# Attention stage of a fused attention and MLP kernel: VectorE normalises before the row maximum, the spread matmul stands behind the scores, and two constants change place in the load queue

## The chip, the cores and the metric

The kernel runs on one core of one Trainium2 chip. The metric is the device time of one execution in microseconds (us), and lower is better. The engines are named as in the profile: PE is TensorE's matmul, PEld its weight load, DVE is VectorE, ACT is ScalarE, POOL is GpSimd, SP is SyncE, which here only issues DMA transfers.

## The reference

The reference computes an attention over 4 batches, 8 heads, 576 tokens and a head size of 64, and then two mixing layers with an MLP each.

```python
scores = scale * np.matmul(q, k.transpose(0, 1, 3, 2))
# heads 0 to 3: mask_local = (rel >= 0) & (rel < 32)
# heads 4 to 7: mask_strided = (rel >= 0) & (pos % 32 equal)
scores = np.where(masks[None, :, :, :], scores, -1000000000.0)
scores = scores - np.max(scores, axis=-1, keepdims=True)
attn = np.exp(scores)
attn = attn / (np.sum(attn, axis=-1, keepdims=True) + 1e-09)
x = np.matmul(attn, v)                 # then heads side by side: (4, 576, 512)
h = xt @ U @ V                         # along the tokens, rank 32
u = x + h.transpose(0, 2, 1)
x = u + np.maximum(u @ w_ch1, 0.0) @ w_ch2
# second layer: the real part of a 2-D FFT in place of U and V, a layer norm, another MLP
```

## The kernel before

The program has two parts. The first is the attention with the low-rank mixing (some 204 us). The second is both MLPs with the Fourier mixing beside them (from 204 us to the end); the change touches nothing in it.

**The steps.** The attention of one batch is cut into 11 steps: steps 0 to 5 are tiles of 96 queries of the four local heads (a window of 128 keys), steps 6 to 9 are tiles of 126 rows of the four strided heads (tokens of one residue stand side by side), and step 10 is the last one, with 72 rows. The steps of all four batches follow each other without a gap, and behind batch 3 come five steps that only finish its work. Each engine has its own program in which the order is written out by hand, and semaphores tie them together.

**TensorE, `pe_step`.** In step n it computes the scores of tile n (`scores`: two matmuls add the mask, four multiply q with k, into one of two PSUM tiles `pair_bank`), turns the probabilities of tile n-2 (`probs_turned`, L1067), multiplies those of tile n-3 with v (`weighted`, L1079, into `o_bank`; column 65 of v is 1, so that it also gives the row sum), and turns the normalised rows of tile n-5 (`x_turned`, L1089). `weighted` may write `o_bank` only when the tile before has been normalised (`s_xn`), since there is one such bank. `scores(n)` waits until ScalarE has read the scores of tile n-2 (`s_probs`).

**The mixing.** With u as weights, `project` (L1105) adds up xn over the tiles of the local heads (in steps 9 and 10) and of the strided heads (in step 4 of the next batch). `mix_split` brings the sum to SBUF in two parts (`s_g`, `s_mix`). `spread` (L1121) multiplies it with the second factor, eight times a batch (steps 0 to 3 and 5 to 8 of the next one); each result lies in the one bank `mix_bank` until VectorE has added it to x (`add_u`, `s_u`), so `spread(i)` waits for `add_u(i-1)`, and `add_u(i)` for `spread(i)` (`s_h`).

**VectorE, `dve_step`.** In step n it takes the row maximum of the new scores (`row_max`, L737), scales it (`shift`, L746), and normalises the tile n-4 that `weighted` made in TensorE's step before: `row_sums` (L712), `inverses` (L718), `norm` (L728).

**ScalarE, `act_step`.** In step n it copies the turned probabilities of tile n-2 (`take_probs`, L489), computes the four exponents of tile n (`exponents`, L498, which waits for `s_nmax`) and copies the turned rows of tile n-5 (`take_xt`).

**Loads.** SP issues all loads of q, k, v and of the constants from one queue, in the order of the program. Batch 1's loads stand behind the constants of the mixing: `v3raw` (the second factor, in three copies below each other), and `ux` (the first factor, `u_loc_sb` and `u_str_sb`). `mix_constants` (L695 to L701) on VectorE prepares `v3` from `v3raw`. It waits until all five of these transfers have landed (`s_const2`), and stands behind step 2 of batch 0. The first `project` (step 9 of batch 0) waits for the same five, the first `spread` (step 0 of batch 1) for `v3`.

Of the kernel before, what the change touches and what calls it, by code (L numbers as in the profile page):

```python
# [13 lines left out]
TT = 96  # L14
# [7 lines left out]
NQ = NL + NS  # L22
# [74 lines left out]
def program(nc, q_loc, k_loc, v_loc, q_str, k_str, v_str, u_loc, u_str, v_mix,  # L97
# [13 lines left out]
    with ctx:  # L111
# [146 lines left out]
        def _(sp):  # L258

            srcs = [(q_loc, k_loc, v_loc), (q_str, k_str, v_str)]  # L260
            def load_qk(b, h):
                if b >= 2:
                    sp.wait_ge(s_scores, NQ * (b - 2) + (NQ if h else NL))
                sp.dma_start(q_sb[h][b % 2][:], srcs[h][0][b]).then_inc(s_qk[h][b % 2], 16)
                sp.dma_start(k_sb[h][b % 2][:], srcs[h][1][b]).then_inc(s_qk[h][b % 2], 16)

            def load_v(b, h):
                if b >= 2:
                    sp.wait_ge(s_o, NQ * (b - 2) + (NQ if h else NL))
                sp.dma_start(vx[h][b % 2][:, :, :, 0:DH].rearrange("p t h d -> p (t h) d"),  # L270
                             srcs[h][2][b]).then_inc(s_v[h][b % 2], 16)
# [97 lines left out]
            load_first()  # L369
            load_v(0, 0)  # L370
            load_qk(0, 1)
            load_v(0, 1)
            for g in range(3):
                sp.dma_start(v3raw[RANK * g:RANK * g + RANK, :], v_mix).then_inc(s_const2, 16)
            sp.dma_start(ux[0][0:TT], u_loc).then_inc(s_const2, 16)
            sp.dma_start(ux[1][:], u_str).then_inc(s_const2, 16)
            for b in range(1, BATCH):
                for h in range(2):
                    load_qk(b, h)
# [301 lines left out]
        def _(dve):  # L681
# [27 lines left out]
            def row_sums(m, mb):  # L709
                g, r = NQ * mb + m, rows_of(m)  # L710
                dve.wait_ge(s_o, g + 1)
                nc.vector.tensor_scalar(rsum[0:r, g % 2, :], o_tile(m)[:, :, DH], 1e-9, None,  # L712
                                        ALU.add).then_inc(s_norm, 1)

            def inverses(m, mb):
                g, r = NQ * mb + m, rows_of(m)
                dve.wait_ge(s_norm, 2 * g + 1)
                nc.vector.reciprocal(rinv[0:r, g % 2, :], rsum[0:r, g % 2, :]).then_inc(s_norm, 1)  # L718

            def norm(m, mb):  # L720

                g, r, h = NQ * mb + m, rows_of(m), int(m >= NL)
                dve.wait_ge(s_norm, 2 * g + 2)
                if m in (0, NL) and mb:
                    dve.wait_ge(s_g, 2 * mb - 1 + h)
                if g >= NQ:
                    dve.wait_ge(s_xt, g - NQ + 1)
                nc.vector.tensor_tensor(xn[h][0:r, m - NL * h, :, :], o_tile(m)[:, :, 0:DH],  # L728
                                        rinv[0:r, g % 2, :].unsqueeze(2).to_broadcast([r, HG, DH]),
                                        ALU.mult).then_inc(s_xn, 1)  # L730
# [42 lines left out]
            def dve_step(n, b, cur, prev):  # L773

                done = (n - 4, b) if n >= 4 and cur else ((n - 4 + NQ, b - 1) if n < 4 and prev else None)
                if prev and n in (0, 5):
                    mix_split(b - 1, n // 5)
                if done:
                    row_sums(*done)
                if cur:  # L780
                    row_max(n, b)
                if done:
                    inverses(*done)
                if cur:
                    shift(n, b)
                if done:
                    norm(*done)
                if prev and n < 4:
                    add_u(b - 1, n)
                if prev and 5 <= n < 9:  # L790
                    add_u(b - 1, n - 1)

            for b in range(BATCH):
                for n in range(NQ):
                    dve_step(n, b, True, b > 0)
                    if b == 0 and n == 2:
                        mix_constants()


# [234 lines left out]
        def _(pe):  # L1034
# [4 lines left out]
            def scores(n, b):  # L1039
                g, r, k, h = NQ * b + n, rows_of(n), keys_of(n), int(n >= NL)  # L1040
                dst = pair_bank[g % 2]
                if g >= 2:
                    pe.wait_ge(s_probs, g - 1)
                if g == 0:
                    pe.wait_ge(s_first, 32)
                elif g == 2 or n == NL or (n == 0 and b):
                    pe.wait_ge(s_qk[h][b % 2], 32 * (b // 2 + 1))
                if h:
                    kind, q0, k0 = 2, SROWS * (n - NL), SROWS * (n - NL)
                else:  # L1050
                    kind, q0, k0 = int(n > 0), TT * n, TT * n
                for a in range(2):
                    mm(dst[0:r, a, 0:2 * k], eye_b[:, 0:r], mask[:, kind, :, 0:k], start=True, stop=False)
                for slot in range(2):
                    for a in range(2):
                        rows = slice(DH * a, DH * a + DH)
                        ins = mm(dst[0:r, a, k * slot:k * slot + k], q_sb[h][b % 2][rows, slot, q0:q0 + r],
                                 k_sb[h][b % 2][rows, slot, k0:k0 + k], start=False, stop=(slot == 1))
                ins.then_inc(s_scores, 1)
# [51 lines left out]
            def spread(mb, i):  # L1111

                c = i // 2
                if i % CT == 0:
                    pe.wait_ge(s_mix, 2 * mb + c // 2 + 1)
                    if mb == 0 and i == 0:
                        pe.wait_ge(s_prep, 10)
                else:
                    pe.wait_ge(s_u, CH * mb + i)
                a = i % 2  # L1120
                mm(mix_bank[:, 0:HALF], mix[:, P * (c % 2):P * (c % 2) + P],  # L1121
                   v3[:, HALF * a:HALF * a + HALF], start=True, stop=True).then_inc(s_h, 1)

            def pe_step(n, b, cur, prev):
                def at(lag):
                    if n >= lag:
                        return (n - lag, b) if cur else None
                    return (n - lag + NQ, b - 1) if prev else None

                if cur:  # L1130
                    scores(n, b)
                for lag, stage in ((2, probs_turned), (3, weighted), (5, x_turned)):
                    if at(lag):
                        stage(*at(lag))
                if prev and n < 4:
                    spread(b - 1, n)
                if prev and n == 4:
                    project(b - 1, 1, range(NL, NQ))
                if prev and 5 <= n < 9:
                    spread(b - 1, n - 1)  # L1140
                if cur and n == 9:
                    project(b, 0, range(4))
                if cur and n == 10:
                    project(b, 0, range(4, NL))
# [275 lines left out]
```

## Time and profile before

| | us |
|---|---|
| median of 3 runs | 1081.46 |
| lowest, highest | 1080.73, 1083.02 |
| the profiled execution, its own time | 1080.81 |
| its span, first to last instruction | 1079.0 |
| PE busy | 1019.2 (94%) |
| DVE busy | 414.3 (38%) |
| ACT busy | 302.5 (28%) |
| mean granted TensorE clock | 0.974 of full |

A row of the timeline gives the start, the duration, the engine, the line, what it writes and reads, and in brackets how long the engine sat idle before it and what ended that. Ends of matmuls are modelled and overlap the next start. A granted clock of 1.00 is 2.4 GHz, 0.50 is 1.2 GHz.

### The profile page before, as it was taken

The page shows a single profiled execution, that of the slowest core. Times are in us where ns is not written, and L with a number is a line of the kernel's source. Part 1 is how long each engine was busy: PE and PEld are TensorE (multiplying, and loading weights), DVE is VectorE, ACT ScalarE, POOL GpSimd, SP SyncE. Part 2 cuts the span into 40 slices and gives each one's busy share as a digit, 9 for nine tenths or more (in the row PEclk, how much of TensorE's full clock was granted, in tenths as well). Part 3 has the DMA queues.
Part 4 walks back from the last instruction along what each step waited for, and adds up shares of the span by engine and source line. Part 5 has one row for each costly group of instructions (what it writes and reads, how often), then busy time and mean ns, then how long its engine had stood idle before and what let it go on. Part 6 is the DMA issues. An engine that isn't in the chain of part 4 may idle for free. (4 is left out here: it accounts for less than half of the span.)

```text
span 1079.0 us, 14596 instructions
## 1 busy us (share of the span) xinstructions
PE 1019.2 (94%) x5736; PEld 907.0 (84%) x5736; DVE 414.3 (38%) x944; ACT 302.5 (28%) x724; POOL 69.6 (6%) x96
## 2 busy tenths in 40 slices
PE   5977777899999999999999989999999999999998
PEld 3756665789999999999999979989999999998997
DVE  2244444542222143335464782645422442212221
ACT  2355554331122233222132251321311321111110
POOL 0000000000000000003131230422000000000000
PEclk8599999799999999999999999999999999999999
DMA  9533200211111255204333462233213531022200
GB/s 251 145 82 105 65 1 1 69 48 74 74 74 47 66 173 170 88 23 110 103 118 127 149 205 71 88 133 118 92 55 127 166 128 59 30 88 88 88 30 30
DMA packets 67222, 101.42 MB, mean 94 GB/s; under 512 B 27185, under 2 KB 34737, under 8 KB 67154
## 3 DMA queue, kind: packets, MB, share of 16 engines
q1 hardware_dynamic: 63666, 90.77, 26.1%
q0 software_dynamic: 3200, 9.45, 3.0%
q8 instruction: 46, 0.75, 0.3%
q10 hardware_dynamic: 288, 0.26, 0.1%
q14 instruction: 22, 0.18, 0.1%
HBM read 67.43 MB, written 33.03 MB: 93 GB/s over the span
## 5 line engine op out<-in xcount | busy, mean ns | idle before, releaser
L810 DVE SCALAR_TENSOR_TENSOR hl<-pair_bank,hh 128x384 fp32r<-128x384 f32 x192 | 106.9, 557 | 519.2 <-ACT hh L545 519.2
L545 ACT ACTIVATE hh<-pair_bank 128x384 fp32r<-128x384 f32 x192 | 94.3, 491 | 629.6 <-PE pair_bank L1170 629.5
L1168 PE MATMUL pair_bank<-uh,w1h 128*128 128x384 f32 x768 | 260.3, 339 | 1.4 <-DVE ul L805 1.4
L1170 PE MATMUL pair_bank<-uh,w1l 128*128 128x384 f32 x768 | 259.5, 338 | 0.0
L1169 PE MATMUL pair_bank<-ul,w1h 128*128 128x384 f32 x768 | 258.5, 337 | 0.0
L1168 PEld LDWEIGHTS pair_bank<-uh,w1h 128*128 128x128 f32 x768 | 145.0, 189 | 8.8 <-DVE ul L805 1.7
L1186 PE MATMUL pair_bank<-w2h,hl 128*128 128x512 f32 x384 | 152.2, 396 | 0.0
L1184 PE MATMUL pair_bank<-w2h,hh 128*128 128x512 f32 x384 | 151.6, 395 | 0.0
L1185 PE MATMUL pair_bank<-w2l,hh 128*128 128x512 f32 x384 | 151.4, 394 | 0.0
L1169 PEld LDWEIGHTS pair_bank<-ul,w1h 128*128 128x128 f32 x768 | 144.7, 188 | 6.8
L1170 PEld LDWEIGHTS pair_bank<-uh,w1l 128*128 128x128 f32 x768 | 144.5, 188 | 0.0
L1186 PEld LDWEIGHTS pair_bank<-w2h,hl 128*128 128x128 f32 x384 | 72.0, 187 | 15.6
L1184 PEld LDWEIGHTS pair_bank<-w2h,hh 128*128 128x128 f32 x384 | 72.2, 188 | 9.1 <-DVE hl L810 0.2
L1185 PEld LDWEIGHTS pair_bank<-w2l,hh 128*128 128x128 f32 x384 | 72.1, 188 | 8.9
L1185 PE MATMUL bank<-w2l,hh 128*128 128x512 f32 x192 | 75.6, 394 | 0.0
L1186 PE MATMUL bank<-w2h,hl 128*128 128x512 f32 x192 | 75.4, 393 | 0.0
L1184 PE MATMUL bank<-w2h,hh 128*128 128x512 f32 x192 | 74.8, 389 | 0.0
L498 ACT ACTIVATE probs<-pair_bank,nmax 96x128 f32<-96x128 f32 (+2 forms) x176 | 49.0, 361 | 16.6 <-DVE nmax L746 16.6
L1079 PE MATMUL bank<-v_loc,probs_t 128*96 128x65 f32 x192 | 24.0, 275 | 29.7 <-DVE xn_loc L728 25.2
L1079 PEld LDWEIGHTS bank<-v_loc,probs_t 128*96 128x96 f32 x192 | 21.1, 187 | 34.1 <-ACT probs_t L489 19.6
L1185 PEld LDWEIGHTS bank<-w2l,hh 128*128 128x128 f32 x192 | 36.0, 188 | 8.9
L1184 PEld LDWEIGHTS bank<-w2h,hh 128*128 128x128 f32 x192 | 36.1, 188 | 8.1
(114 smaller groups left out, 1042.0 us busy)
## 6 DMA issues: line engine op xcount, KB each, us to landing
wraw<-w SPq DMA_DIRECT2D x64, 256.0 KB, 3.2
half<-res SPq DMA_DIRECT2D x36, 256.0 KB, 2.1
res<-half SPq DMA_DIRECT2D x12, 768.0 KB, 5.8
u_in<-un_t SPq DMA_DIRECT2D x12, 768.0 KB, 5.3
u_t<-acts SPq DMA_DIRECT2D x4, 1152.0 KB, 5.1
u_in<-u_t SPq DMA_DIRECT2D x6, 768.0 KB, 5.7
mixed<-res SPq DMA_DIRECT2D x18, 256.0 KB, 2.4
x<-mixed POOLq DMA_DIRECT2D x24, 192.0 KB, 5.8
```

The source lines that it names most:

```text
L498: ins = nc.scalar.activation(probs[0:r, g % 4, k * i:k * i + k], pair_bank[g % 2][0:r, i // 2, k * (i % 2):k * (i % 2) + k], ACT.Exp, bias ...
L545: nc.scalar.activation(hh[:, s % 2, :], hid_bank[s % 2][:, 0:GT], ACT.Relu).then_inc(s_hh, 1)
L810: nc.vector.scalar_tensor_tensor(hl[:, s % 2, :], hid_bank[s % 2][:, 0:GT], 0.0, hh[:, s % 2, :].bitcast(f32), ALU.max, ALU.subtract).then ...
L1079: ins = mm(o_bank[0:r, VC * i:VC * i + VC], probs_t[0:k, g % 2, r * i:r * i + r], vx[h][mb % 2][0:k, m - NL * h, i, :], start=True, stop=True)
L1168: mm(dst, w1h[:, f, c, :], uh[i][:, c, :], start=(c == 0), stop=False)
L1169: mm(dst, w1h[:, f, c, :], ul[i][:, c, :], start=False, stop=False)
L1170: ins = mm(dst, w1l[:, f, c, :], uh[i][:, c, :], start=False, stop=(c == CT - 1))
L1184: mm(out_bank[t][:], hh[:, s % 2, part], w2h[:, f, :], start=(f == 0), stop=False)
L1185: mm(out_bank[t][:], hh[:, s % 2, part], w2l[:, f, :], start=False, stop=False)
L1186: mm(out_bank[t][:], hl[:, s % 2, part], w2h[:, f, :], start=False, stop=(f == FP - 1)).then_inc(s_used, 1)
```

## The change

Three things are moved; no instruction is added or taken away.

1. In `dve_step` the normalisation of the finished tile (`row_sums`, `inverses`, `norm`) stands first, ahead of `mix_split`, `row_max` and `shift`. Before, its three instructions lay between and behind those.
2. In `pe_step` the spreads of steps 1 to 3 and 6 to 8 stand right behind the scores; those of steps 0 and 5 stay behind `x_turned`.
3. The two transfers of `ux` are issued ahead of batch 0's strided v, the three of `v3raw` behind it; and `mix_constants` stands behind step 10 of batch 0, no longer behind step 2.

```diff
             load_qk(0, 1)
+            sp.dma_start(ux[0][0:TT], u_loc).then_inc(s_const2, 16)
+            sp.dma_start(ux[1][:], u_str).then_inc(s_const2, 16)
             load_v(0, 1)
             for g in range(3):
                 sp.dma_start(v3raw[RANK * g:RANK * g + RANK, :], v_mix).then_inc(s_const2, 16)
-            sp.dma_start(ux[0][0:TT], u_loc).then_inc(s_const2, 16)
-            sp.dma_start(ux[1][:], u_str).then_inc(s_const2, 16)
...
                 done = (n - 4, b) if n >= 4 and cur else ((n - 4 + NQ, b - 1) if n < 4 and prev else None)
+                if done:
+                    row_sums(*done)
+                    inverses(*done)
+                    norm(*done)
                 if prev and n in (0, 5):
                     mix_split(b - 1, n // 5)
-                if done:
-                    row_sums(*done)
                 if cur:
                     row_max(n, b)
-                if done:
-                    inverses(*done)
-                if cur:
                     shift(n, b)
-                if done:
-                    norm(*done)
...
-                    if b == 0 and n == 2:
+                    if b == 0 and n == NQ - 1:
                         mix_constants()
...
                 if cur:
                     scores(n, b)
+                if prev and 1 <= n < 4:
+                    spread(b - 1, n)
+                if prev and 6 <= n < 9:
+                    spread(b - 1, n - 1)
                 for lag, stage in ((2, probs_turned), (3, weighted), (5, x_turned)):
                     if at(lag):
                         stage(*at(lag))
-                if prev and n < 4:
-                    spread(b - 1, n)
+                if prev and n in (0, 5):
+                    spread(b - 1, n - n // 5)
                 if prev and n == 4:
                     project(b - 1, 1, range(NL, NQ))
-                if prev and 5 <= n < 9:
-                    spread(b - 1, n - 1)
```

VectorE in steps 3 and 4 of batch 0. `v_87<-v3raw` are the two instructions of `mix_constants`, `rmax` and `nmax` the maximum, `rsum`, `rinv` and `xn_loc` the normalisation. Before:

```order
L737 TENSOR_REDUCE rmax<-pair_bank 96x4
L746 TENSOR_SCALAR nmax<-rmax 96x4
L697 CAST v_87<-v3raw 96x576
L700 TENSOR_TENSOR v_87<-v3raw,v_87 32x576
L737 TENSOR_REDUCE rmax<-pair_bank 96x4
L746 TENSOR_SCALAR nmax<-rmax 96x4
L712 TENSOR_SCALAR rsum<-bank 96x4
L737 TENSOR_REDUCE rmax<-pair_bank 96x4
L718 RECIPROCAL rinv<-rsum 96x4
L746 TENSOR_SCALAR nmax<-rmax 96x4
L728 TENSOR_TENSOR xn_loc<-bank,rinv 96x256
```

Now, VectorE at the same place:

```order
L737 TENSOR_REDUCE rmax<-pair_bank 96x4
L746 TENSOR_SCALAR nmax<-rmax 96x4
L737 TENSOR_REDUCE rmax<-pair_bank 96x4
L746 TENSOR_SCALAR nmax<-rmax 96x4
L712 TENSOR_SCALAR rsum<-bank 96x4
L718 RECIPROCAL rinv<-rsum 96x4
L728 TENSOR_TENSOR xn_loc<-bank,rinv 96x256
L737 TENSOR_REDUCE rmax<-pair_bank 96x4
L746 TENSOR_SCALAR nmax<-rmax 96x4
```

The two instructions that wait for the constants have left this place (they now stand behind the maximum of step 10), and the three of the normalisation stand together ahead of the maximum.

TensorE in step 7 of batch 1: scores, the turned probabilities, `weighted`, the turned rows, and the spread (`v_87,mix`). Before:

```order
L1057 MATMUL pair_bank<-k_str_71,q_str_70 126x126 x4
L1067 MATMUL bank<-ident,probs 128x96 [waits s_pt_sb,s_probs]
L1067 MATMUL bank<-ident,probs 128x96 x3
L1079 MATMUL bank<-v_loc_73,probs_t 96x65 [waits s_xn,s_pt_sb]
L1079 MATMUL bank<-v_loc_73,probs_t 96x65 x3
L1089 MATMUL bank<-ident,xn_loc 128x96 [waits s_xt_sb,s_xn]
L1089 MATMUL bank<-ident,xn_loc 128x96
L1121 MATMUL bank<-v_87,mix 128x288 [waits s_u]
```

Now, TensorE in the same step:

```order
L1054 MATMUL pair_bank<-k_str_71,q_str_70 126x126 x4
L1118 MATMUL bank<-v_87,mix 128x288 [waits s_u]
L1064 MATMUL bank<-ident,probs 128x96 [waits s_pt_sb,s_probs]
L1064 MATMUL bank<-ident,probs 128x96 x3
L1076 MATMUL bank<-v_loc_73,probs_t 96x65 [waits s_xn,s_pt_sb]
L1076 MATMUL bank<-v_loc_73,probs_t 96x65 x3
L1086 MATMUL bank<-ident,xn_loc 128x96 [waits s_xt_sb,s_xn]
L1086 MATMUL bank<-ident,xn_loc 128x96
```

The spread has moved from the end of the step to right behind the scores, ahead of the two groups that wait for ScalarE and VectorE.

## Rows read from the trace of the kernel before

**Rows 1.** The page's head: the span and TensorE's busy time.
```profile
span 1079.0 us, 14596 instructions
PE 1019.2 (94%) x5736; PEld 907.0 (84%) x5736; DVE 414.3 (38%) x944; ACT 302.5 (28%) x724; POOL 69.6 (6%) x96
```

**Rows 2.** Busy time by stretch: length, PE, PEld, DVE, ACT, POOL, granted clock, DMA.
```profile
6.20:14.10 7.90, 6.71 (x71) 4.88 (x70) 2.56 (x6) 4.10 (x14) 0.00 (x0) 1.00 1.14 310
14.10:24.50 10.40, 0.24 (x3) 0.05 (x1) 3.25 (x9) 1.26 (x5) 0.00 (x0) 0.61 1.07 268
24.50:53.90 29.40, 26.84 (x138) 21.28 (x138) 7.04 (x26) 10.64 (x35) 0.00 (x0) 0.50 0.60 150
57.60:186.70 129.10, 98.02 (x884) 78.37 (x882) 59.70 (x213) 66.33 (x198) 0.00 (x0) 1.00 0.17 48
186.70:190.50 3.80, 2.30 (x20) 1.89 (x18) 1.83 (x6) 0.94 (x2) 0.00 (x0) 1.00 0.00 0
190.50:203.90 13.40, 9.78 (x38) 7.52 (x38) 6.12 (x20) 5.41 (x13) 0.00 (x0) 0.50 0.08 21
...
300.00:1079.00 779.00, 771.84 (x4059) 702.17 (x4057) 299.30 (x591) 185.85 (x400) 69.36 (x92) 1.00 0.30 98
```

**Rows 3.** Timeline of the start, PE and DVE (start, duration, engine, line, idle before).
```profile
10.75 0.39 PE L1053 MATMUL pair_bank<-mask,eye_b 128*96 128x256 bf16 x2
...
12.86 0.38 PE L1053 MATMUL pair_bank<-mask,eye_b 128*96 128x256 bf16 x2
...
21.04 0.46 DVE L697 CAST v<-v3raw 96x576 fp32r<-96x576 f32 x1 [9.67 <-DMA u_str_sb<-u_str]
...
24.55 1.51 PE L1079 MATMUL bank<-v_loc,probs_t 128*96 128x65 f32 x8 [10.21 <-DVE xn_loc L728]
...
57.68 0.38 PE L1053 MATMUL pair_bank<-mask,eye_b 128*96 128x256 bf16 x2
```

**Rows 4.** Busy time as in rows 2: steps 6 to 10 of batch 1, then one whole batch.
```profile
81.24:100.70 19.46, 15.30 (x137) 12.32 (x136) 8.27 (x31) 9.75 (x31) 0.00 (x0) 1.00 0.41 116
100.70:143.71 43.01, 32.66 (x295) 26.12 (x294) 19.90 (x71) 22.11 (x66) 0.00 (x0) 1.00 0.18 52
```

**Rows 5.** What PE waited for from 57.68 to 186.74 us: total, times, longest.
```profile
PE bank L1079 <- DVE xn_loc L728: 17.1, 18, 1.2
PE bank L1079 <- DVE xn_str L728: 12.1, 12, 1.1
```

**Rows 6.** Timeline of step 7 of batch 1, three engines.
```profile
84.70 0.38 PE L1053 MATMUL pair_bank<-mask,eye_b 128*126 128x252 bf16 x2
...
85.76 0.68 DVE L737 TENSOR_REDUCE rmax<-pair_bank 126x4 f32<-126x504 f32 x1 [0.28 <-PE pair_bank L1057]
...
86.68 1.14 ACT L498 ACTIVATE probs<-pair_bank,nmax 126x126 f32<-126x126 f32 x4
...
87.12 0.86 PE L1079 MATMUL bank<-v_loc,probs_t 128*96 128x65 f32 x8 [0.93 <-DVE xn_loc L728]
...
87.94 0.38 PE L1121 MATMUL bank<-v,mix 96*128 96x288 f32 x1
...
88.16 0.38 PE L1053 MATMUL pair_bank<-mask,eye_b 128*126 128x252 bf16 x2
...
88.36 0.46 DVE L765 TENSOR_TENSOR acts<-bank,xt_str 128x288 f32<-128x288 f32 x1 [1.38 <-PE bank L1121]
```

**Rows 7.** Timeline of the five closing steps, DVE and PE.
```profile
190.65 0.15 DVE L712 TENSOR_SCALAR rsum<-bank 126x4 f32<-126x4 f32 x1
...
191.05 0.42 DVE L728 TENSOR_TENSOR xn_str<-bank,rinv 126x256 f32<-126x256 f32 x1
```
```profile
188.82 1.06 PE L1079 MATMUL bank<-v_str,probs_t 126*126 126x65 f32 x8 [1.49 <-DVE xn_str L728]
```

**Rows 8.** The DMA issues of v3raw and v_str: duration ns min/median/max; then v_str's landing.
```profile
L374 SPq DMA_DIRECT2D v3raw<-v_mix x3: 421/423/4893, 10.7 to 16.1; - x3
```
```profile
DMA to landing us min/median/max: 5.0/6.5/9.0
```

## The prediction

> **What bounds the kernel now.** I read the page's head first: TensorE is busy for 1019.2 of a span of 1079.0 us [rows 1], so at most some 60 us can come from its idle time, and only TensorE's clock could give more. The table by stretch says where: from 300 us on PE is busy for 771.84 of 779.00 us at full clock, and the change does not reach there. What can move lies before 204 us, in three stretches [rows 2]. At the start PE stands still from 14.1 to 24.5 us. After it, the granted clock is 0.50 (1.2 GHz) until 53.9 us. From 57.6 to 186.7 us the clock is 1.00, but PE is busy for 98.02 of 129.10 us only.
>
> **The stall at the start.** The timeline shows a DVE instruction that waited 9.67 us for the last of the five constants, and then PE's `weighted(1)`, which waited 10.21 us for xn [rows 3]. DVE takes its instructions in order, so the maxima of tile 3 and 4 and the first normalisation all stood behind `mix_constants`.
>
> **The waits in the steps.** In batches 1 to 3 PE waits at one place alone, ahead of `weighted`: 129.10 - 98.02 = 31.1 us [rows 2] in 33 steps, 17.1 + 12.1 = 29.2 of them for xn [rows 5]. One step shows why [rows 6]: masks at 84.70, DVE's maximum at 85.76 when the scores are done, and behind it the rest of the normalisation, so that `weighted` starts at 87.12 after 0.93 us idle. DVE had been free of work for 0.28 us before the maximum, while the tile to normalise lay ready.
>
> **Constants and their preparation.** Without the wait, PE goes on at 12.86 us into step 4. What it has to do until step 0 of batch 1 I take from steps at full clock. Steps 6 to 10 of batch 1 kept PE busy for 15.30 us [rows 4]; batch 0 has no spread there (steps 6 to 8), and one is 88.16 - 87.94 = 0.22 us [rows 6], so 15.30 - 0.66 = 14.6. Step 3 took 12.86 - 10.75 = 2.11 us [rows 3]; step 4 is the same work, step 5 has two more matmuls, for which I add 0.15: 2.1 + 2.3 = 4.4. Together 19.0 us, so step 0 of batch 1 starts at 31.9 and not at 57.68 [rows 3]: **25.8 us less**. Some 10 of these are the stall, the rest is slow clock and waits. This holds if PE does not stand still again. Before, the clock fell only when PE had stood still, and in the 7.90 us ahead of it, with 1.2 us idle in them, it was 1.00 [rows 2].
>
> What is late next: batch 0's strided v and the constants. v3raw's first issue was held for 4.89 us (10.7 to 15.6) [rows 8], and v's issue may now be held in that way; add the longest landing of v_str, 9.0 us [rows 8], and it is there at 24.6 at the latest. Earliest is the order of before: all seven transfers had landed at 21.04 [rows 3], and the bytes ahead of that point are the same. PE wants v_str in step 9. A step without spread is 3.46 - 0.93 - 0.22 = 2.3 us of work [rows 6], so step 9 starts at 12.86 + 4.4 + 3 x 2.3 = 24.2, reaches `weighted` 1.5 us later, at 25.7, and wants the constants after that. So both ends of the bound fit, the late one by 1.1 us. Were it to miss, PE would lose the difference and perhaps the clock. Batch 1's q and k stand behind the same bytes as before and are wanted at 31.9, over 10 us after 21.04. `mix_constants` itself costs DVE the 0.46 us of its cast [rows 3] and a subtraction that is at most twice as long, some 1.3 us, now ahead of the normalisation in step 0 of batch 1; step 10 leaves DVE some 1.7 us, so I take 0.
>
> **Normalising first.** The three instructions take 191.05 - 190.65 + 0.42 = 0.82 us from the first's start to the last's end [rows 7]. `weighted(n-4)` ends about 0.15 us before the masks of step n. Counted from those masks: xn is there at 0.8, and scores end at 1.06 [rows 6], so the maximum is not delayed. PE comes to `weighted` at 87.12 - 0.93 - 84.70 = 1.5 us, with the spread ahead of it 1.7. Wait: none. The cost is the cover it needs: 0.82 us must fit ahead of 1.06; where a late `add_u` or `mix_split` stands before it, the maximum slips, and the exponents with it. DVE's whole load is 19.90 us a batch against PE's 32.66 [rows 4], ACT's is 22.1.
>
> **Spread behind the scores.** It adds 0.22 us ahead of `weighted` and takes it from the step's end, so nothing for PE. It lets `add_u(n)` run right after `shift`: before, DVE waited 1.38 us for it [rows 6], and that wait stood ahead of the next normalisation. The new wait is PE's, for `add_u(n-1)`, with `probs_turned` and `weighted` queued behind it. In a step of 2.5 us DVE does maximum, shift and add from 1.06 to 2.5, so the add is done when the next step starts, 0.9 us before the spread asks. After steps 0 and 5, whose spread comes last, `add_u` ends some 0.7 us into the next step and xn is there at 1.5 against 1.6: no room. `mix_split` (two instructions of 256 columns as the 0.42 us of the normalisation [rows 7], so 0.9 us) lies between the normalisation and the end of the scores. I allow 0.5 us in all for these six places. Bounds: 0 and the wait of today, 31.1.
>
> ScalarE: its exponents begin at 2.2 and end at 3.4; `scores(n+2)` asks for them at 5.0.
>
> Sum for batches 1 to 3: 31.1 - 0.5 = **30.6 us less**, that is PE's 32.7 us for each batch of 43.0.
>
> **The closing steps.** From 186.7 to 203.9 us PE has less to hide behind; it was idle for 1.5 + 3.6 = 5.1 us [rows 2]. The first wait, 1.49 us for xn behind `mix_split`, goes [rows 7]. The others turn into waits for `add_u`, for the next normalisation and for ScalarE's casts; step by step I get 3.3 us idle where there were 5.1, so 1.8 less. The clock matters more: it is 0.50 from 190.5 on, over 9.78 us of PE's work [rows 2]; at full clock about half of that, some 4.7 us, would go. Bounds are 1.8 (the same clock) and 6.5 (full clock throughout). I take 4.5, since PE idles less but still has two gaps ahead of the project. **4.5 us less.**
>
> Total 25.8 + 30.6 + 4.5 = 60.9 us. The profiled execution took 1080.81 with its span of 1079.0, so 1019.9; against the median of 1081.46 it is 1020.6. I forecast 1020.5. The second part starts earlier and follows rigidly, as PE bounds it.
>
> **Rivals.**
>
> *Waits that remain, 16%.* The compressed step has less slack: if each of the 40 steps left keeps 0.45 us (half of today's) because DVE's latencies between engines add up, 18 us come back: 1038. For it speaks the margin of 0.1 us behind steps 0 and 5; against it that DVE is busy for 61% of the new step.
>
> *The clock falls once in batch 0, 12%.* v_str or the constants land after 25.8, PE stands still, and the clock goes to 0.50 as at 16 us before. The slow steps cost 26.84 - 14.5 = 12 us at most, below: with the stall some 1033. The Trainium skill, in "DMA: Bandwidth & Descriptors", Specifications, asks for pieces of at least 512 B for full rate, and v's rows are 256 B; by that v_str would be the slow one. The landing of 9.0 us at most [rows 8] covers it already.
>
> *The maximum becomes the bound, 6%.* DVE now waits for `weighted` before it takes a maximum. If that closes a loop, the steps stay at 43.0 us a batch and only start and end gain: 1081 - 26 - 2 = 1053.
>
> *The clock never holds, 3%, slower than before.* PE runs gaps of a fraction of a us at each step. If the granted clock went to 0.50 for batches 1 to 3, PE's work would take 1.85 times as long (the 26.84 us of the slow stretch [rows 2] are step 4 from `weighted` on to step 9, by the sum above 14.5 at full clock): 3 x 32.7 x 1.85 = 181 against 129 now, 52 more, and batch 0 would give some 11 only: about 1122. It decides from the point where more than two of the three batches run slow. The rows speak against it: with 24% idle the clock was 1.00 from 57.6 to 186.7 us [rows 2]. The Trainium skill, in "TensorE: Matmul & The Clock Gate", section "A second HAM failure mode: psum-queue depth-cycling", tells of a kernel whose short idles between groups made the clock swing between the levels; by that rule this rival would hold, and the trace does not agree for these steps.
>
> *No effect, 1%*: within 0.2%, if something outside the trace sets the start.
>
> **How the numbers follow.** The forecast has 62%, with a range of its own of 1015 to 1027 (tail at either bound, 0 to 6 us of small waits). To leave out no more than 2 in 10 the range takes in the first two rivals: 1014 to 1038. Faster by over 0.2% (about what a measurement of this kernel can tell from no change) 0.96, same 0.01, slower 0.03.
>
> **What would show it.** In the new profile: no PE wait over 1.5 us between 7 and 32 us, clock 1.00 there, step 0 of batch 1 near 32 us; batches of about 33 us; PE's waits ahead of `weighted` under 3 us in all from there to the closing steps; the second part's first matmul near 143 us. Wrong would be: a wait for v_str or `s_const2` in step 9; waits of PE's spread for `add_u`; idle ahead of `scores` for ScalarE; DVE's maximum long after the scores end.

## The result and the profile after

| | before | after |
|---|---|---|
| median, us | 1082.24 (4 runs) | 1013.63 (4 runs: 1010.36 to 1015.38) |
| the profiled execution | 1080.81 | 1010.36 |
| its span | 1079.0 | 1008.5 |

The ratio is 0.9364, with a 95% interval of 0.9333 to 0.9394. The forecast was 1020.5, the range 1014 to 1038: the sign and the places were right, the gain of 68.6 us in the medians is 7.7 more than the 60.9 of the sum, and the time lies 0.4 us below the range. The profiled execution after is the fastest of its four, so in the two traces the gain is 70.5 us. The ratios leave out the slow executions, that is single times above 1092 us of the kernel before and one of 1074.14 of the variant without the normalisation (expectations below mention them).

The page's head after, against [rows 1]:

```profile
span 1008.5 us, 14596 instructions
PE 994.5 (99%) x5736; PEld 893.0 (89%) x5736; DVE 421.7 (42%) x944; ACT 297.7 (30%) x724; POOL 69.1 (7%) x96
```

The span fell by 70.5 us. PE's idle time fell by 45.8 only, from 59.8 to 14.0; its busy time fell by 24.7, for the same 5736 matmuls. Part of that is slow clock that is gone; another part is what the prediction left out.

Busy time by stretch after (length, PE, PEld, DVE, ACT, POOL, granted clock, DMA), against [rows 2]. Step 0 of batch 1 starts at 30.54, the closing steps at 122.86, the second part at 134.80:

```profile
6.20:14.10 7.90, 6.65 (x72) 4.96 (x72) 4.51 (x12) 5.11 (x18) 0.00 (x0) 1.00 1.14 312
14.10:24.50 10.40, 10.40 (x117) 8.92 (x116) 7.73 (x26) 8.68 (x29) 0.00 (x0) 1.00 1.17 281
24.50:30.54 6.04, 6.04 (x50) 5.14 (x50) 3.64 (x11) 3.54 (x13) 0.00 (x0) 1.00 1.08 283
30.54:122.86 92.32, 92.32 (x884) 78.14 (x882) 66.21 (x214) 61.78 (x198) 0.00 (x0) 1.00 0.38 101
122.86:130.00 7.14, 5.12 (x45) 4.36 (x43) 5.07 (x18) 3.52 (x8) 0.00 (x0) 1.00 0.00 0
130.00:134.80 4.80, 3.98 (x15) 2.70 (x13) 2.19 (x5) 2.88 (x7) 0.00 (x0) 0.64 0.22 58
```

The stretch in which PE stood still [rows 2] is now full. Batches 1 to 3 take 92.32 us with no idle time at all, where they took 129.06. And the same 884 matmuls are busy for 92.32 us, not for 97.98 as before. The kernel before, from step 0 of batch 1 to the closing steps, and then the closing steps:

```profile
57.68:186.74 129.06, 97.98 (x884) 78.38 (x883) 59.70 (x213) 66.33 (x198) 0.00 (x0) 1.00 0.17 48
186.74:203.85 17.11, 11.99 (x57) 9.35 (x56) 7.95 (x25) 6.34 (x14) 0.00 (x0) 0.61 0.06 16
```

What PE waited for after, from 7 to 122.86 us (total, times, longest), the whole list, against [rows 5]:

```profile
PE pair_bank L1050 <- ACT probs L498: 1.2, 1, 1.2
```

The one wait that is left comes ahead of the masks at 9.41 us and was there before. All 33 waits ahead of `weighted` are gone, and none took their place.

One step after, step 7 of batch 1 (start, duration, engine, line), against [rows 6]:

```profile
49.37 0.38 PE L1050 MATMUL pair_bank<-mask,eye_b 128*126 128x252 bf16 x2
49.50 0.15 DVE L712 TENSOR_SCALAR rsum<-bank 96x4 f32<-96x4 f32 x1
...
49.89 0.42 DVE L728 TENSOR_TENSOR xn_loc<-bank,rinv 96x256 f32<-96x256 f32 x1
...
50.32 0.40 PE L1118 MATMUL bank<-v,mix 96*128 96x288 f32 x1
50.44 0.68 DVE L737 TENSOR_REDUCE rmax<-pair_bank 126x4 f32<-126x504 f32 x1
...
50.56 0.49 PE L1064 MATMUL bank<-ident,probs 96*128 96x96 f32 x4
...
50.89 0.82 PE L1076 MATMUL bank<-v_loc,probs_t 128*96 128x65 f32 x8
...
51.23 0.46 DVE L765 TENSOR_TENSOR acts<-bank,xt_str 128x288 f32<-128x288 f32 x1
```

The normalisation ends at 50.31, the maximum starts 1.07 us after the masks as before, the add runs 0.9 us after the spread and not after a wait. `weighted` starts at 50.89, 0.33 us after the turned group, while that group's record still runs until 51.05. The step takes 51.71 - 49.37 = 2.34 us, where the forecast had 2.53.

By part, from the starts of the parts in the two traces:

| | before | after | less | forecast |
|---|---|---|---|---|
| start, to step 0 of batch 1 | 57.68 | 30.54 | 27.1 | 25.8 |
| batches 1 to 3 | 129.06 | 92.32 | 36.7 | 30.6 |
| closing steps | 17.11 | 11.94 | 5.2 | 4.5 |
| second part, to the end of the span | 875.15 | 873.7 | 1.4 | 0 |

The closing steps after, PE:

```profile
125.19 0.40 PE L1118 MATMUL bank<-v,mix 96*128 96x288 f32 x1 [0.55 <-DVE acts L765]
...
126.02 1.06 PE L1076 MATMUL bank<-v_str,probs_t 126*126 126x65 f32 x8 [0.18 <-DVE xn_str L728]
...
128.09 0.70 PE L1076 MATMUL bank<-v_str,probs_t 72*72 72x65 f32 x8 [0.66 <-DVE xn_str L728]
...
129.79 0.41 PE L1086 MATMUL bank<-ident,xn_str 126*128 126x126 f32 x2 [0.63 <-ACT xt_str L481]
131.02 0.47 PE L1086 MATMUL bank<-ident,xn_str 72*128 72x72 f32 x2 [0.82 <-ACT xt_str L481]
131.28 3.87 PE L1102 MATMUL bank<-xn_str,u_str_sb 126*96 126x256 f32 x10
```

The first wait of before, 1.49 us [rows 7], is gone, the spread waits 0.55 us for the add, and the gaps left sum to 2.84. The clock falls behind them, and the project takes 3.87 us; in a batch it takes 2.35.

### The profile page after: what moved, and what is told of

It is laid out like the page before. It is cut to its first block, busy times and chain, and to the rows that moved or that the text cites. A ratio compares the mean times of both kernels' runs of the same rounds, so it can differ in the third digit from the quotient of the medians.

```text
span 1008.5 us, 14596 instructions
## 1 busy us (share of the span) xinstructions
PE 994.5 (99%) x5736; PEld 893.0 (89%) x5736; DVE 421.7 (42%) x944; ACT 297.7 (30%) x724; POOL 69.1 (7%) x96
## 4 chain that ended last, share of the span: by engine, by line
PE 93%; DVE 2%; DMA 1%; issue 1%; ACT 1%; POOL 1%; SPq 0%; POOLq 0%; ACTq 0%; DVEq 0%
PE pair_bank L1169 13%; PE pair_bank L1167 13%; PE pair_bank L1168 13%; PE pair_bank L1185 8%; PE pair_bank L1184 8%; PE pair_bank L1183 8%; PE bank L1184 4%; PE bank L1185 4%; PE bank L1183 4%; PE bank L1076 3%; PE pair_bank L1054 3%; PE bank L1230 2%; PE bank L1102 2%; PE bank L1064 2%; PE bank L1247 1%
## 5 line engine op out<-in xcount | busy, mean ns | idle before, releaser
L1185 PEld LDWEIGHTS bank<-w2h,hl 128*128 128x128 f32 x192 | 36.0, 188 | 7.8
L802 DVE TENSOR_TENSOR ul<-u_in,uh 128x384 fp32r<-128x384 f32 x72 | 41.5, 577 | 0.0
```

The lines of the kernel that those rows point to most:

```text
L802: nc.vector.tensor_tensor(low, src, high.bitcast(f32), ALU.subtract).then_inc(s_ul, 1)
L1185: mm(out_bank[t][:], hl[:, s % 2, part], w2h[:, f, :], start=False, stop=(f == FP - 1)).then_inc(s_used, 1)
```

## The experiments

Two theories stood for the 7 us by which the gain exceeded the forecast. **D**: a wait costs more than the idle time that the profile shows for it, since a PE that waits has to let the group of matmuls ahead run out, and one that goes on covers that end with the next group. **S**: idle time shown is the whole price, and the rest came from elsewhere. A third, **C**, came with the first runs: that a PE which idles in the steps loses the clock in some executions.

**The normalisation alone**, on the kernel before:

```diff
                 if done:
                     row_sums(*done)
+                    inverses(*done)
+                    norm(*done)
+                if prev and n in (0, 5):
+                    mix_split(b - 1, n // 5)
                 if cur:
                     row_max(n, b)
-                if done:
-                    inverses(*done)
-                if cur:
                     shift(n, b)
-                if done:
-                    norm(*done)
```

> The kernel before with the normalisation moved ahead of the maximum alone. Theory D (each wait that goes gives the idle time that the profile shows for it and, beside it, about 0.17 us: the end of the matmul group ahead, which a PE that waits has to let run out and a PE that goes on covers with the next group): the steps of batches 1 to 3 fall from 3.46 to about 2.5 us, a batch from 43.0 to 32 or 33, the stall at the start and the slow clock behind it stay; 1040 +- 6 in all. Rival S (a wait is worth the idle shown and no more; what came beyond the forecast came from the start, the closing steps or the second part): the batches stop at 32.7 and PE's busy time in them stays at 98 us; about 1047.

Measured: 1034.6 us (1032.58 to 1039.6), ratio 0.956 (0.948 to 0.964). One batch of it:

```profile
79.12:111.66 32.54, 31.91 (x296) 26.01 (x294) 21.60 (x72) 21.13 (x66) 0.00 (x0) 1.00 0.27 79
```

The batch falls from 43.01 [rows 4] to 32.54, already below PE's busy time of before (32.66), on which S counts. PE's busy time fell to 31.91. It also lost 11.1 us at the start: step 0 of batch 1 came at 46.58. Behind the stall PE was never idle from 24.0 on, and the mean clock from there to 46.58 was 0.69, where it had been 0.50 to 53.9 before. The low clock did not end at once when the waits were gone; for the first 12 us of unbroken work it stayed:

```profile
24.00:36.00 12.00, 12.00 (x76) 10.27 (x75) 4.82 (x15) 5.67 (x20) 0.00 (x0) 0.50 1.14 295
```

**The spread alone**, on the kernel before:

```diff
                 if cur:
                     scores(n, b)
+                if prev and 1 <= n < 4:
+                    spread(b - 1, n)
+                if prev and 6 <= n < 9:
+                    spread(b - 1, n - 1)
...
-                if prev and n < 4:
-                    spread(b - 1, n)
+                if prev and n in (0, 5):
+                    spread(b - 1, n - n // 5)
```

> The kernel before with the spreads behind the scores alone. The wait for the normalisation behind the maximum stays: xn comes 2.35 us after the masks, weighted and x_turned follow it, so a step with a spread takes 3.24 us and not 3.46. Both theories: 24 spreads less 6, each 0.22 us, so 4 to 5 us less, 1077. If the spread was what delayed DVE (its wait of 1.38 us ahead of the add), the step falls by more: under 1065.

Measured: 1082.64 us, ratio 0.9989 (0.9944 to 1.0035): no difference that can be told, and the interval reaches from some 6 us less to 4 us more. A batch at full clock is 42.13 us, 0.9 less than before, so 2.7 in three, where 4 to 5 had been expected. Here stands the trace's surprise, batches 1, 2 and 3 of one execution:

```profile
57.76:99.89 42.13, 32.90 (x295) 26.39 (x294) 19.90 (x71) 21.77 (x66) 0.00 (x0) 1.00 0.34 93
99.89:149.88 49.99, 43.28 (x296) 34.29 (x295) 19.99 (x71) 21.77 (x66) 0.00 (x0) 0.76 0.16 45
149.88:192.01 42.13, 32.88 (x296) 26.39 (x294) 19.90 (x71) 21.78 (x66) 0.00 (x0) 1.00 0.00 1
```

The same work took 7.9 us more in the second of them, at a clock of 0.76. The prediction had taken the clock of 1.00 in the trace of before as a rule for these steps.

**The constants alone**, both the load order and the place of `mix_constants`, on the kernel before:

```diff
+            sp.dma_start(ux[0][0:TT], u_loc).then_inc(s_const2, 16)
+            sp.dma_start(ux[1][:], u_str).then_inc(s_const2, 16)
             load_v(0, 1)
...
-                    if b == 0 and n == 2:
+                    if b == 0 and n == NQ - 1:
                         mix_constants()
```

> The kernel before with the load order and the place of mix_constants changed alone. The stall of 10.2 us and the slow clock until 54 us go, the waits in the steps stay. Step 0 of batch 1 starts at 19.0 + 12.86 + 7 waits of 0.9 = 38 us (theory D: 37, S: 38) and not at 57.68; batches as before, 43.0 us; 1062 +- 3. If the constants land late, a stall in step 9 instead and over 1070.

Measured: 1064.81 us (1061.73 to 1074.13), ratio 0.985 (0.975 to 0.995). Step 0 of batch 1 came at 38.87, 18.8 us earlier than before; the batch at full clock was 43.02. Two of its three batches ran at clocks of 0.82 and 0.77 in the profiled execution, the longest of the four, and took 48.3 and 51.3 us.

**The change without the normalisation:** the diff of the first experiment taken back from the changed kernel.

> The changed kernel with the normalisation put back behind the maximum, the other two parts kept. Both theories: PE waits again ahead of weighted in each step, some 0.7 us with the spread ahead of it, 0.9 without. D: a batch takes its 30.8 us and 11 times (idle shown + 0.17), about 41; the time is 1013 + 37 + 7 + 3 = 1056 to 1060. S: a batch takes 30.8 and the idle shown alone, about 39; 1050. PE's busy time in a batch tells them apart: 32.6 under D, 30.8 under S.

Measured: 1059.41 us (1055.03 to 1063.57), ratio 0.977 (0.967 to 0.987), so the normalisation is worth some 46 to 48 us beside the other two parts. A batch at full clock:

```profile
85.79:127.92 42.13, 32.87 (x296) 26.36 (x294) 19.99 (x71) 21.73 (x66) 0.00 (x0) 1.00 0.18 52
```

It lasts 11.4 us longer than the changed kernel's 30.77; 9.3 are idle, and 2.1 are busy time that the same work did not have. D named 41 and 32.6, S 39 and 30.8: D holds, with 0.19 us for each of 11 waits. Another batch of the same execution took 47.43 us, at a clock of 0.82.

**The changed kernel, again**, on one chip with the next three:

> The changed kernel itself, beside the next three on one chip. The single times of the kernel before spread from 1076 to 1111 in the last call, and three traces of kernels that keep the waits show a batch of 47 to 51 us in which the granted clock is 0.76 to 0.82, where the clean batch is 42 to 43. Theory C (PE idle a quarter of the time in these steps lets the clock fall in some executions; a PE without waits never does): all times of this kernel within 1009 to 1017, the rest of its spread from the closing steps. Rival (the chip varies by itself): its times spread like those of before, by 20 us or more.

Measured: 1011.77 us (1009.31 to 1014.08) beside a median of 1085.14 before, ratio 0.9335 (0.9297 to 0.9373). Its six executions lie within 4.8 us. The eleven of the kernel before lie between 1076.63 and 1091.50, with a mean clock of 0.979 in the shortest and 0.959 in the longest.

**The change without the spread:** the diff of the second experiment taken back from the changed kernel.

> The changed kernel with the spreads put back at the end of the steps. The normalisation alone brought a batch to 32.54 us, the changed kernel has 30.77: a batch of 32.5, so 3 x 1.77 = 5.3 us more, and some 1 to 2 in the closing steps: 1019 to 1021 beside 1013 of the changed kernel. If the order of the spread matters only together with the place of the normalisation in another way, no difference.

Measured: 1019.36 us (1018.15 to 1021.79), ratio 0.9407 (0.9369 to 0.9445). A batch is 32.53 us as expected:

```profile
63.19:95.72 32.53, 31.91 (x296) 26.01 (x295) 21.58 (x72) 21.08 (x66) 0.00 (x0) 1.00 0.27 80
```

The three batches are 5.3 us longer than the changed kernel's, and the closing steps take 14.22 us against 12.58. So the spread is worth 7.6 us beside the normalisation; without it the times show nothing and the trace some 2.7 us in the batches (the second experiment). A reading that fits the rows, not tested by itself: while xn comes late, a spread ahead of `weighted` fills a wait only in part; with xn early, what counts is that VectorE need not wait for the spread before its next normalisation.

**The change without the load order:**

```diff
-            sp.dma_start(ux[0][0:TT], u_loc).then_inc(s_const2, 16)
-            sp.dma_start(ux[1][:], u_str).then_inc(s_const2, 16)
             load_v(0, 1)
             for g in range(3):
                 sp.dma_start(v3raw[RANK * g:RANK * g + RANK, :], v_mix).then_inc(s_const2, 16)
+            sp.dma_start(ux[0][0:TT], u_loc).then_inc(s_const2, 16)
+            sp.dma_start(ux[1][:], u_str).then_inc(s_const2, 16)
```

> The changed kernel with the load order of before; mix_constants stays behind step 10. All five constants landed at 21.0 us before, the first that wants them is the project at 25.8, mix_constants at 28.9; strided v lands earlier than now. So no difference: within 2 us of the changed kernel, step 0 of batch 1 at 30.5. If the load order matters, PE waits in step 9 or later.

Measured: 1013.2 us (1008.72 to 1014.28), ratio 0.9338 (0.9296 to 0.9381), the changed kernel's own. Step 0 of batch 1 at 30.75, no new wait. The load order is worth nothing that can be told here; the place of `mix_constants` is what ended the stall. It was not put back by itself, but with the normalisation alone step 0 of batch 1 came at 46.58, 15.8 us later than here.

**Matmuls in the gaps of the closing steps**, in the changed kernel:

```diff
+            FILL_AT, FILL = {2: 3, 3: 5, 4: 5}, {2: 2, 3: 2, 4: 3}
...
                 for lag, stage in ((2, probs_turned), (3, weighted), (5, x_turned)):
+                    if not cur and lag == FILL_AT.get(n):
+                        for _ in range(FILL[n]):
+                            mm(bank[0], warm[:, 0:P], warm[:], start=True, stop=True)
                     if at(lag):
```

> The changed kernel with seven matmuls of a zero tile in the closing steps, where PE waits (two ahead of the last weighted, two and three ahead of the last turned rows), each about 0.22 us at full clock; their results are never read. If the low clock there (0.64 from 130.0 to 134.8 in the profile, the project at 3.87 us where 2.35 is full clock) comes of these gaps, the clock stays at 1.00, closing steps take about 10.4 us and not 11.9, and the median falls by 1.5 to 3, with less spread. If not, the fillers cost up to 0.5 us.

Measured: 1009.69 us (1008.33 to 1011.43), ratio 0.9315 (0.9278 to 0.9352). Its closing steps, and after them those of the changed kernel on the same chip:

```profile
123.23:133.70 10.47, 9.10 (x63) 6.63 (x63) 7.27 (x23) 6.39 (x14) 0.00 (x0) 1.00 0.10 27
```
```profile
123.23:135.81 12.58, 9.78 (x57) 7.40 (x56) 7.27 (x22) 6.50 (x14) 0.00 (x0) 0.77 0.08 22
```

The clock stays at 1.00 and the steps take 2.1 us less, which is also the difference of the medians (1.5 us less than the 11.94 of the trace after above). But the two ratios' intervals overlap, so the gain is shown by the traces and not by the times. The median of this version is the lowest of all.

**One more wait in each step**, in the changed kernel:

```diff
-                pe.wait_ge(s_pt_sb, g + 1)
+                pe.wait_ge(s_pt_sb, min(g + 2, NQ * BATCH))
```

> The changed kernel with one more wait: weighted of tile n-3 waits for ScalarE's copy of the probabilities that were turned just ahead of it, which it does not need. In the profile of the changed kernel that copy ends 0.78 us after weighted could start, while the end of the turned group's record is 0.17 to 0.22 us behind that start. So in each step 0.78 us of time and 0.56 to 0.6 of idle shown. Theory D: 40 steps x 0.78 = 31, some 1043; a clean batch 39 us with PE busy for 32.6 of them. Rival S (idle shown is the whole price): PE busy stays at 30.8, a batch is 37 and the time 1035.

Measured: 1048.89 us (1048.02 to 1049.33), ratio 0.9693 (0.9661 to 0.9725). One batch:

```profile
77.66:117.46 39.80, 33.14 (x296) 26.37 (x295) 22.26 (x71) 21.83 (x66) 0.00 (x0) 1.00 0.19 56
```

And one of its waits, ahead of `weighted`:

```profile
84.39 0.38 PE L1050 MATMUL pair_bank<-mask,eye_b 128*96 128x256 bf16 x2
...
85.56 0.49 PE L1064 MATMUL bank<-ident,probs 96*128 96x96 f32 x4
86.62 0.73 PE L1076 MATMUL bank<-v_str,probs_t 72*72 72x65 f32 x8 [0.57 <-ACT probs_t L489]
```

A wait that has nothing to do with the normalisation or with VectorE costs 9.03 us a batch, of which 6.66 are shown as idle and 2.37 as busy time of the same matmuls. D had named a batch of 39 with 32.6 busy, S one of 37 with 30.8. In the row the turned group starts at 85.56 and its record ends at 86.05, 0.57 before `weighted`; without a wait `weighted` starts 0.33 us behind such a group (50.56 to 50.89 in the changed kernel's step), so 1.06 - 0.33 = 0.73 us are lost where 0.57 are shown. The profile models the ends of matmuls, so what is measured is the price of the wait; that the part above the idle time is the end of the group ahead is the reading that fits the rows. The time is 6 us above D's 1043: the wait cost 0.82 us a step in the batches and not 0.78, and the start and the closing steps lost 10.3 us.

This run bears on C too. PE idles 6.66 us of each batch, and yet all three batches ran at a clock of 1.00, and the four executions lie within 1.3 us of each other, with mean clocks of 0.993 to 0.995. So idle time in every step does not bring the clock down each time.

**The normalisation's last instruction twice**, in the changed kernel:

```diff
...
-                nc.vector.tensor_tensor(xn[h][0:r, m - NL * h, :, :], o_tile(m)[:, :, 0:DH],
-                                        rinv[0:r, g % 2, :].unsqueeze(2).to_broadcast([r, HG, DH]),
-                                        ALU.mult).then_inc(s_xn, 1)
+                for sem_of in (s_again, s_xn):
+                    nc.vector.tensor_tensor(xn[h][0:r, m - NL * h, :, :], o_tile(m)[:, :, 0:DH],
+                                            rinv[0:r, g % 2, :].unsqueeze(2).to_broadcast([r, HG, DH]),
+                                            ALU.mult).then_inc(sem_of, 1)
+                    if sem_of is s_again:
+                        dve.wait_ge(s_again, g + 1)
```

> The changed kernel with the last instruction of the normalisation issued twice, the second after the first has ended: 0.45 us more ahead of each maximum on VectorE. VectorE's step then takes 0.82 + 0.45 + 0.71 + 0.20 + 0.40 to 0.60 = 2.6 to 2.8 us where PE's takes 2.34. If the cover is as thin as that, VectorE bounds the eight steps with a spread and a batch takes 33 to 34 us: 1019 to 1023. If VectorE's share of 72% of a batch is the measure, there is room: under 1015.

Measured: 1021.1 us (1020.2 to 1023.43), ratio 0.943. A batch takes 32.15 us, 1.4 more than the 30.77, with PE idle for 0.76. The expectation's 33 to 34 was too high, since most steps did not grow. Step 1 of batch 2, from its masks to those of step 2, here and then in the changed kernel:

```profile
66.48 0.38 PE L1053 MATMUL pair_bank<-mask,eye_b 128*96 128x256 bf16 x2
69.60 0.38 PE L1053 MATMUL pair_bank<-mask,eye_b 128*96 128x256 bf16 x2
```
```profile
63.90 0.38 PE L1050 MATMUL pair_bank<-mask,eye_b 128*96 128x256 bf16 x2
66.57 0.38 PE L1050 MATMUL pair_bank<-mask,eye_b 128*96 128x256 bf16 x2
```

That is 3.12 us against 2.67, and step 6 takes 2.86 against 2.41: steps 1 and 6, behind those with `mix_split` and the late spread, lose all of the 0.45 us. Step 4 loses 0.24, and the other eight 0.24 together. So the cover is gone in two steps of eleven and nearly enough in the others, though VectorE is busy for 72% of a batch of the changed kernel.

**The change without the normalisation, again**, on another chip:

> The changed kernel with the normalisation put back behind the maximum, as before, on the same chip as the kernel with the filled waits. Theory C: times from 1053 up to 1070, with the mean granted clock lower where the time is longer; three of the four executions of the last call were above 1058.

Measured: a median of 1059.21 us, ratio 0.979 (0.975 to 0.983); beside the one of 1074.14 the executions took 1055.47 to 1065.47, with a mean clock from 0.995 down to 0.979. Its three batches in the profiled execution:

```profile
38.11:80.24 42.13, 32.88 (x295) 26.38 (x294) 19.90 (x71) 21.77 (x66) 0.00 (x0) 1.00 0.44 117
80.24:122.36 42.12, 32.88 (x296) 26.36 (x294) 19.98 (x71) 21.78 (x66) 0.00 (x0) 1.00 0.19 54
122.36:174.31 51.95, 45.25 (x295) 35.87 (x294) 19.90 (x71) 21.78 (x66) 0.00 (x0) 0.73 0.01 1
```

**The same kernel with its waits filled**, on yet another chip. The matmuls of zeros go to the bank of the turned rows, so PE first waits until ScalarE has read it:

```diff
                 for lag, stage in ((2, probs_turned), (3, weighted), (5, x_turned)):
+                    if lag == 3 and cur and (b or n > 5):
+                        pe.wait_ge(s_xt_sb, NQ * b + n - 5)
+                        for _ in range(2):
+                            mm(xt_bank[:], warm[:, 0:P], warm[:], start=True, stop=True)
                     if at(lag):
```

> The changed kernel with the normalisation put back behind the maximum, so that PE waits in each step, and two matmuls of 512 columns of zeros placed into that wait, from step 6 of batch 0 on (their results are never read). They take 0.43 us and the wait with its tail is 0.9 to 1.0 us, so the path is not longer. Without them this kernel took 1055.0 to 1074.1 in ten executions, with a mean clock of 0.968 to 0.995, and in two of its profiles a batch of 47 or 52 us had a clock of 0.82 or 0.73. Theory C (PE idle a fifth to a quarter of the time lets the clock fall in some executions): the clock is 1.00 through all batches, no execution above 1058 of the fast level (closing steps apart), mean clock 0.992 or more in all. Rival (the clock falls for another cause): the spread stays, clocks of 0.98 and below among six executions.

Measured: 1057.2 us, all six executions between 1056.81 and 1057.56, with a mean clock of 0.992 or 0.993, ratio 0.9759 (0.9722 to 0.9796). One batch:

```profile
80.20:122.40 42.20, 37.73 (x318) 27.90 (x316) 20.00 (x71) 21.71 (x66) 0.00 (x0) 1.00 0.18 53
```

PE does more work, its batches are as long as without the filling (42.2 us against 42.1), and the spread of 10 us and more has shrunk to 0.8. That is what theory C foretold, but it is not proof. Without the filling three executions of ten had a mean clock below 0.99, so six without a fall could also come by chance, about once in eight times (0.7 to the sixth power); and the unfilled kernel did not run on this chip, where the kernel before still spread from 1076.17 to 1087.79. The run also shows that with the clock held the waits keep the time at 1057, so the gain of the changed kernel is not a gain of clock in the batches.

## Why the prediction was right or wrong, point by point

- **The stall at the start: right.** The two instructions of `mix_constants` stood ahead of the maximum; moved, the stall is gone and the clock stays at 1.00. Forecast 31.9 for step 0 of batch 1, measured 30.54. Of the 1.4 us between them, 0.9 lie in steps 6 to 10, which the sum took from steps with a wait each, so for the reason of the next point but one. The rest lies in steps 3 to 5: the step of 2.11 us that they were taken from took 1.96 after.
- **v_str and the constants late: did not come.** The bound of 24.6 us was on the right side; PE never waited for them. The issue of v was not held, as the bound had allowed for: it went out at 10.93 us, and no v_str took longer than 9.0 to land. The load order, to which the prediction gave no gain, shows none. The rival of the clock falling in batch 0 fell with it.
- **The waits in the steps: the mechanism right, the term mis-sized, and this is the step that failed.** The prediction took the idle time of the 33 steps, 31.1 us, as the most that the going of the waits would give, and PE's 32.7 us for each batch as the floor; it says that "only TensorE's clock could give more". At the same full clock a batch takes 30.77. The busy time of before holds, at each wait, the end of the group ahead, which a PE that goes on covers with the next group: 97.98 - 92.32 = 5.7 us in 33 steps, 0.17 each. The extra wait shows the same at another semaphore, with 2.37 us in 11 steps. The term measured 36.7 us and not 30.6, and the upper bound "the wait of today, 31.1" was no bound. By how little the time left the range is chance, since the ten executions of the changed kernel lie on both sides of 1014; the 5.7 us are not.
- **The allowance of 0.5 us for the steps with `mix_split` and the late spread: not needed.** There is no wait in batches 1 to 3. But the prediction's "no room" behind steps 0 and 5 was right: with 0.45 us more on VectorE the steps that follow them each lost the whole 0.45.
- **The spread: half right.** It costs PE nothing and frees the add, as told. What it is worth (1.77 us a batch beside the normalisation) was not priced apart.
- **The closing steps: right in kind.** 5.2 us less against 4.5; gaps of 2.84 us against a forecast of 3.3, and the clock fell once more, for less of the work (0.64 over 4.8 us). How much of it falls differs by execution: the same closing steps took 12.58 us in the second trace of the changed kernel, which is 4.5 less than the 17.11 of before.
- **The second part follows rigidly: right within 1.4 us.** No row ties these to the change. They lie all but wholly in one stretch in which the execution of before had a lower clock and did fewer matmuls. Before, and then the same stretch after, 69.05 us earlier:

```profile
643.85:663.85 20.00, 18.31 (x100) 16.99 (x99) 6.86 (x13) 3.54 (x9) 0.00 (x0) 0.91 0.36 120
```
```profile
574.80:594.80 20.00, 18.30 (x107) 16.97 (x106) 6.86 (x13) 3.71 (x10) 0.00 (x0) 1.00 0.35 120
```

  In the profiled executions of all the variants, none of which touches it, the second part took 872.8 to 878.8 us.
- **The rivals.** Waits that remain, and the maximum as the bound, did not come. "The clock never holds" did not come either, but its evidence was read too firmly: in three kernels that keep the waits, profiled executions show batches at 0.73 to 0.82. And that before "the clock fell only when PE had stood still" is not what its own rows show: from 190.5 us the clock was 0.50, and in the 3.80 us ahead PE had been busy for 2.30, with no wait longer than 1.49 [rows 2, rows 7]. The Trainium skill's warning, in "TensorE: Matmul & The Clock Gate", section "A second HAM failure mode: psum-queue depth-cycling", that short idles between groups of matmuls make the clock swing, was set aside as "the trace does not agree". In some executions of the variants with such waits the clock did swing; the change takes those idles away, so that the rule spoke for it and not against it.

## What to carry to other kernels

The floor of this TensorE stage was not its busy time: each wait added to that busy time the end of the group ahead, some 0.17 to 0.22 us, so the price of a wait is the step with it less the same work back to back (two groups' starts, taken from a place where PE does not wait). A trace is one execution: where PE idles a little in every step, ask for the spread of the times and the granted clock of each before reading a full clock as a rule. And on an in-order engine, put the short work for which another engine waits ahead of the work whose input comes later, and a preparation whose consumer is far away behind the last thing that somebody waits for.

## What the runs showed that had not been expected

- The same batch of work took 42.13 us at a clock of 1.00 and 49.99 or 51.95 at a mean of 0.76 or 0.73, in kernels in which PE is idle for 9.2 us of a batch, and in some executions only.
- With two matmuls of zeros in each wait, of no use to the result, six executions lay within 0.8 us of each other, and seven in the closing gaps kept the clock at 1.00 and made the closing steps 2.1 us shorter.
- A change of order that cannot be told from nothing alone (the spread, ratio 0.9989) is worth 7.6 us beside another (1019.36 against 1011.77).
- After the stall the clock stayed at 0.50 for at least 12 us in which PE was not idle at all (the normalisation alone, 24.0 to 36.0 us).
- A step on VectorE that grows by 0.45 us costs the whole 0.45 in two steps of eleven and little in the others, so the cover has to be asked for step by step.
